# MLP behind attention on one core: blocks of 256 tokens, six of eight pairs of feature tiles of the second layer by Strassen's seven products, h read from PSUM

### What is the reference?

```python
def _moe_ref(x, w_in, w_out) -> np.ndarray:      # x 2304 x 512, w_in 512 x 2048, w_out 2048 x 512
    h = x @ w_in
    sp = np.where(h > 20.0, h, np.log1p(np.exp(np.minimum(h, 20.0))))
    g = h * np.tanh(sp)
    return (g @ w_out).astype(np.float32)
```

### What does the change do?

All blocks have 256 tokens, nine of them, with four chunks of 1024 columns each (four feature tiles x 256 tokens). The 16 feature tiles of the second layer are taken as eight pairs ("twins"). For twins 0 and 1 the product of gates (256 tokens x 256 features) and weights (256 x 512) is formed as before, by four products of 512 columns. For twins 2 to 7 it is formed as a 2x2x2 block product with seven products of 256 columns, from sums of gates, which VectorE makes in every chunk but the first, and from sums of weights, which are made once by VectorE and GpSimd. Its seven results are collected in PSUM over a block, and `sum_y` on VectorE combines them into the output in place of ScalarE's copies. h isn't copied any more: cap and gate read PSUM, and `hidden` waits for the gate of two chunks ahead. `gh` and `gl` have one slot for each twin of a chunk in place of three slots for chunks. `x_rec` now shares its place with `y_sb`.

In the diff, lines of "..." also stand where removed lines are left out.

```diff
-TB = 512
-NB = 5
+TB = 256
+NB = TOKENS // TB
 KC = DM // P
 FT = DF // P
-W_FIRST = 4
...
+CHUNKS = 4
+TWINS = FT // 2
+PLAIN = 2
+HALF_T, HALF_M = TB // 2, DM // 2
+BY_VECTOR = (2, 3, 4, 5)
+BY_POOL = (6, 7)
+PRODUCTS = ((0, 0, (2, 0)), (2, 2, (0, 0)), (3, 6, (1, 0)), (1, 1, (3, 0)), (6, 3, (0, 1)), (4, 4, (3, 1)), (5, 5, (2, 1)))
+ORDINARY = ((0, 0, 0), (2, 2, 0), (1, 0, 1), (3, 2, 1))
...
         wout_hi = sb2("wout_hi", [P, FT, DM], F32R)
...
+        t_hi = sb2("t_hi", [P, TWINS - PLAIN, 3, HALF_M], F32R)
+        with ExitStack() as early_sums:
+            t_raw = early_sums.enter_context(nc.sbuf_tensor("t_raw", [P, TWINS - PLAIN, 3, HALF_M], F32))
+        t_lo = sb2("t_lo", [P, TWINS - PLAIN, 3, HALF_M], F32R)
+        m_sb = sb2("m_sb", [P, 2, CHUNKS * TB])
+        s_sb = sb2("s_sb", [P, 2, 3, HALF_T])
+        gh = sb2("gh", [P, 2, 7, HALF_T], F32R)
+        gl = sb2("gl", [P, 2, 7, HALF_T], F32R)
         ps_h = top.enter_context(nc.psum_tensor("ps_h", [P, 4, 512], F32))
...
+        def hidden_banks(c):
+            return ps_h[:, 2 * (c % 2):2 * (c % 2) + 2, :].rearrange("p a b -> p (a b)")
+        def gates(c):
+            return m_sb[:, c % 2, :].rearrange("p (q j i t) -> p q j i t", q=2, j=2, i=2)
         block = top.enter_context(nc.Block())
...
+                        rows = src[e:e + 1, :, a - zero:z - zero]
+                        sp.dma_start(x_rec[e * D:e * D + D, :, a - first_token(b):z - first_token(b)],
+                                     rows.to_broadcast([D, KC, z - a])).then_inc(r_loaded, 16)
             def store_r(late, e):
                 sp.wait_ge(rt_taken, 2 * late + 2)
@@ -491,10 +488,10 @@
                 sp.dma_start(dst[e, :, FULL:S], src[8 * pairs:9 * pairs, e * D:e * D + D]).then_inc(r_stored, 16)
             def store_y(b):
...
+                for t in range(2):
+                    sp.wait_ge(y_taken, 2 * b + t + 1)
...
+                if b > 0:
+                    pool.wait_ge(h_done, CHUNKS * b)
                 for k in range(KC):
                     src, hi, lo = x_raw[:, k, :], xb_h[:, k, :], xb_l[:, k, :]
                     nc.gpsimd.tensor_scalar(hi, src, 1.0, 1.0, ALU.mult, ALU.mult).then_inc(xb_hi, 1)
-                    pool.wait_ge(xb_hi, KC * (b - 1) + k + 1)
+                    pool.wait_ge(xb_hi, KC * b + k + 1)
                     nc.gpsimd.tensor_tensor(lo, src, hi.bitcast(F32), ALU.subtract).then_inc(xb_split, 1)
...
+            def weights_of(n, twin):
+                a1, a2, b1, b2 = raw_twin(twin)
+                t1, t2, t4 = [t_raw[:, twin - PLAIN, j, :] for j in range(3)]
+                nc.gpsimd.tensor_tensor(t1, a2, a1, ALU.subtract).then_inc(p_sums, 1)
+                pool.wait_ge(p_sums, 4 * n + 1)
+                nc.gpsimd.tensor_tensor(t2, b2, t1, ALU.subtract).then_inc(p_sums, 1)
+                nc.gpsimd.tensor_tensor(a2, b2, a2, ALU.subtract).then_inc(p_sums, 1)
+                pool.wait_ge(p_sums, 4 * n + 3)
+                nc.gpsimd.tensor_tensor(t4, b1, t2, ALU.subtract).then_inc(p_sums, 1)
+                pool.wait_ge(p_sums, 4 * n + 4)
+                f = slice(2 * twin, 2 * twin + 2)
+                nc.gpsimd.tensor_scalar(wout_hi[:, f], wout_raw[:, f], 1.0, 1.0, ALU.mult, ALU.mult).then_inc(p_hi, 1)
+                nc.gpsimd.tensor_scalar(t_hi[:, twin - PLAIN], t_raw[:, twin - PLAIN], 1.0, 1.0, ALU.mult,
+                                        ALU.mult).then_inc(p_hi, 1)
+                pool.wait_ge(p_hi, 2 * n + 2)
+                nc.gpsimd.tensor_tensor(wout_lo[:, f], wout_raw[:, f], wout_hi[:, f].bitcast(F32),
+                                        ALU.subtract).then_inc(p_ready, 1)
+                nc.gpsimd.tensor_tensor(t_lo[:, twin - PLAIN], t_raw[:, twin - PLAIN],
+                                        t_hi[:, twin - PLAIN].bitcast(F32), ALU.subtract).then_inc(p_ready, 1)
...
             step(15, 1)
             step(16, 0)
+            scale_x(1)
             pool.wait_ge(w_out_loaded, 16 * FT)
             for e in range(2):
                 pool.wait_ge(pv_done[e], PAIRS)
-            for c in range(W_FIRST, 8):
-                split_w_out(c)
+            weights_of(0, BY_POOL[0])
             split_x(1)
-            for c in range(8, FT):
-                split_w_out(c)
+            weights_of(1, BY_POOL[1])
             for b in range(2, NB):
+                scale_x(b)
                 split_x(b)
...
             def hidden(b, c):
...
+                if isinstance(b, int) and b == 0:
+                    if c == 1:
+                        for e in range(2):
+                            pe.wait_ge(x_taken[e], PAIRS)
+                    elif c > 1:
+                        pe.wait_ge(g_mul, c - 1)
+                else:
+                    pe.wait_ge(g_mul, chunk_at(b, c) - 1)
+                for j in range(4):
+                    f = 4 * c + j
+                    o = hidden_banks(c)[:, j * TB:(j + 1) * TB]
+                    if isinstance(b, int) and b == 0:
+                        pe.wait_ge(w_in_split, f + 1)
+                    for k in range(KC):
+                        if f == 0:
+                            pe.wait_ge(xb_split, KC * b + k + 1)
+                        wh, wl = win_hi[:, k, f * P:f * P + P], win_lo[:, k, f * P:f * P + P]
+                        nc.tensor.matmul(o, wh, xb_h[:, k, :], start=(k == 0), stop=False)
+                        nc.tensor.matmul(o, wh, xb_l[:, k, :], start=False, stop=False)
+                        mm = nc.tensor.matmul(o, wl, xb_h[:, k, :], start=False, stop=(k == KC - 1))
+                mm.then_inc(h_done, 1)
+            def wait_weights(twin):
+                if twin < PLAIN:
+                    pe.wait_ge(w_ready, twin + 1)
+                elif twin in BY_VECTOR:
+                    pe.wait_ge(w_ready, PLAIN + 2 * (BY_VECTOR.index(twin) + 1))
+                else:
+                    pe.wait_ge(p_ready, 2 * (BY_POOL.index(twin) + 1))
+            def multiply(o, q, gate, twin, weight, width, start, stop):
+                g_h, g_l = gh[:, q, gate, :], gl[:, q, gate, :]
+                w_h, w_l = [weight_at(twin, weight, width, hi) for hi in (True, False)]
+                nc.tensor.matmul(o, g_h, w_h, start=start, stop=False, skip_group_check=True)
+                nc.tensor.matmul(o, g_h, w_l, start=False, stop=False, skip_group_check=True)
+                return nc.tensor.matmul(o, g_l, w_h, start=False, stop=stop, skip_group_check=True)
             def project(b, c):
...
+                for q in range(2):
+                    twin = 2 * c + q
+                    pe.wait_ge(g_split, 2 * chunk_at(b, c) + q + 1)
+                    if isinstance(b, int) and b == 0:
+                        if twin == 0:
+                            pe.wait_ge(rt_taken, 4)
+                        wait_weights(twin)
+                    elif twin == 0:
+                        pe.wait_ge(y_taken, 2 * b)
+                    if twin < PLAIN:
+                        for gate, weight, bank in ORDINARY:
+                            mm = multiply(ps_y[:, bank, :], q, gate, twin, weight, DM,
+                                          twin == 0 and weight == 0, False)
                     else:
...
+                        for gate, weight, (bank, half) in PRODUCTS:
+                            mm = multiply(ps_y[:, bank, half * HALF_M:(half + 1) * HALF_M], q, gate, twin, weight,
+                                          HALF_M, twin == PLAIN and bank > 1 and half == 0, twin == TWINS - 1)
+                    mm.then_inc(projected, 1)
...
             hidden(0, 0)
             turn_reciprocals(1, 1)
-            for c in range(1, 4):
+            hidden(0, 1)
+            for c in range(2, CHUNKS):
                 hidden(0, c)
...
+                project(0, c - 2)
+            def one_block(b):
+                for c in range(CHUNKS):
+                    hidden(b, c)
+                    if c < 2:
+                        project(b - 1, c + 2)
+                    else:
+                        project(b, c - 2)
+            one_block(1)
             with pe.Fori(2, NB) as b:
                 one_block(b)
-            project(NB - 1, 7)
+            for c in range(2, CHUNKS):
+                project(NB - 1, c)
         def pt_place(e, kts, half):
@@ -987,55 +990,44 @@
             for n in range(PAIRS + 1):
                 step(n, n % 2)
...
             def tanh_softplus(b, c):
-                m = m_sb[:, c % 2, :]
-                act.wait_ge(cap_done, chunks_until(b) + c + 1)
+                m, g = m_sb[:, c % 2, :], chunk_at(b, c)
+                act.wait_ge(cap_done, g + 1)
                 nc.scalar.activation(m, m, ACT.Exp).then_inc(exp_m, 1)
-                act.wait_ge(exp_m, chunks_until(b) + c + 1)
+                act.wait_ge(exp_m, g + 1)
                 nc.scalar.activation(m, m, ACT.Ln, bias=1.0).then_inc(ln_m, 1)
-                act.wait_ge(ln_m, chunks_until(b) + c + 1)
```

(207 more changed lines are left out.)

191 lines of the change are left out of this document (23 added, 168 removed).

### What did one profiled run look like?

How to read it: one execution, slowest core, us unless ns; L and a number is a source line. 1 busy time by engine, 2 the same in 40 slices (tenths; PEclk the granted TensorE clock), 3 DMA queues, 4 the chain that set the end, 5 groups by cost and what they waited for, 6 DMA issues and landing times.

```text
span 625.3 us, 12063 instructions
## 1 busy us (share of the span) xinstructions
PE 616.8 (99%) x4596; PEld 474.8 (76%) x4596; DVE 333.4 (53%) x577; ACT 431.6 (69%) x699; POOL 262.1 (42%) x220
## 2 busy tenths in 40 slices
PE   8899999999999999999999999999999999999997
PEld 5566666666666689888888888888888888888886
DVE  6687887878878765644433424343243435243342
ACT  5687887877878848848665388666486664687563
POOL 3768787877878399990001530004320006000000
PEclk9899999999999999999999999999999999999999
DMA  5777776777766760500000330000510000100001
GB/s 194 187 224 229 207 222 190 219 229 230 206 188 188 196 176 2 134 18 18 0 1 0 106 97 1 0 1 0 134 67 0 0 0 0 67 0 1 0 0 67
DMA packets 40832, 59.40 MB, mean 95 GB/s; under 512 B 4816, under 2 KB 24912, under 8 KB 40784
## 3 DMA queue, kind: packets, MB, share of 16 engines
q1 hardware_dynamic: 40784, 58.76, 32.1%
HBM read 42.60 MB, written 9.51 MB: 83 GB/s over the span
## 4 chain that ended last, share of the span: by engine, by line
PE 96%; DMA 2%; POOL 1%; DVE 0%; SPq 0%; issue 0%; ACT 0%; POOLq 0%
PE ps_s L754 13%; PE ps_s L682 12%; PE ps_y L858 11%; PE ps_h L835 11%; PE ps_y L857 11%; PE ps_h L834 11%; PE ps_h L833 11%; PE ps_y L859 10%; PE ps_t L722 6%; DMA raw_b<-qk_in 1%; POOL wout_raw L547 1%; PE ps_t L740 1%; DMA qk_b<-qk_a 1%; POOL qk_a L555 0%; DVE raw_b L1050 0%; DVE qk_a L1053 0%
## 5 line engine op out<-in xcount | busy, mean ns | idle before, releaser
L1151 DVE TENSOR_TENSOR h_sb<-h_sb,m_sb 128x1024 f32<-128x1024 f32 x36 | 48.9, 1358 | 145.4 <-ACT m_sb L1005 145.4
L1084 DVE TENSOR_SCALAR_CACHE_REDUCE minus_s<-ps_s 128x576 f32<-128x576 f32 x144 | 106.1, 754 | 29.9 <-PE ps_s L682 27.5
L858 PE MATMUL ps_y<-wout_lo,gh 128*128 128x512 f32 x288 | 113.0, 392 | 0.0
L857 PE MATMUL ps_y<-wout_hi,gh 128*128 128x512 f32 x288 | 112.7, 391 | 0.0
L859 PE MATMUL ps_y<-wout_hi,gl 128*128 128x512 f32 x288 | 112.3, 390 | 0.0
L835 PE MATMUL ps_h<-xb_h,win_lo 128*128 128x512 f32 x256 | 100.8, 394 | 0.0
L994 ACT ACTIVATE h_sb<-ps_h 128x512 f32<-128x512 f32 x72 | 41.9, 595 | 85.2 <-PE ps_h L835 84.8
L834 PE MATMUL ps_h<-xb_l,win_hi 128*128 128x512 f32 x256 | 100.4, 392 | 0.0
L833 PE MATMUL ps_h<-xb_h,win_hi 128*128 128x512 f32 x256 | 99.6, 389 | 0.0
L682 PE MATMUL ps_s<-qk_b,qk_a 64*128 64x288 f32 (+1 forms) x320 | 95.1, 427 | 4.2 <-DMA qk_b<-qk_a 3.1
L933 ACT ACTIVATE prob<-minus_s,neg_max 128x576 f32<-128x576 f32 x128 | 97.7, 767 | 0.2 <-DVE minus_s L1084 0.2
(11 more groups left out here) (78 smaller groups left out, 1075.8 us busy)
## 6 DMA issues: line engine op xcount, KB each, us to landing
raw_b<-qk_in SPq DMA_DIRECT2D x15, 576.0 KB, 5.0
start_t<-qk_in SPq DMA_DIRECT2D x14, 576.0 KB, 5.2
v_st<-v_in SPq DMA_DIRECT2D x32, 160.0 KB, 3.8
x_transposed<-xt SPq DMA_DIRECT2D x64, 72.0 KB, 4.0
y_out<-y_sb SPq DMA_DIRECT2D x18, 256.0 KB, 2.0
qk_b<-qk_a SPq DMA_DIRECT2D x30, 144.0 KB, 2.6
win_raw<-w_in SPq DMA_DIRECT2D x16, 256.0 KB, 5.2
wout_raw<-w_out SPq DMA_DIRECT2D x16, 256.0 KB, 5.3
```

The source lines that it names most:

```text
L857: nc.tensor.matmul(o, g_h, wout_hi[:, f, :], start=(f == 0), stop=False)
L858: nc.tensor.matmul(o, g_h, wout_lo[:, f, :], start=False, stop=False)
L1084: nc.vector.tensor_scalar(minus_s[:, ring(word)], ps_s[:, score_buf(word, m, p), :, 0:SIDE], -1.0, None, ALU.mult, ALU.min, accum_out=neg_ ...
L1151: nc.vector.tensor_tensor(h_sb[:, c % 2, :], h_sb[:, c % 2, :], m_sb[:, c % 2, :], ALU.mult).then_inc(g_mul, 1)
```

### How long did it take before?

| | before |
|---|---|
| median of 3 runs | 627.24 us |
| span of the profiled execution | 625.3 us |
| TensorE busy (matmuls) | 616.8 us, 99% |
| TensorE weight loads busy | 474.8 us, 76% |
| VectorE / ScalarE / GpSimd busy | 333.4 / 431.6 / 262.1 us |
| share of TensorE in the chain that ended last | 96% |
| granted TensorE clock over the last 38 of the span's 40 slices | 0.9 of full speed or more |

### What happened to the run time?

Change in run time: +1.7%.

The changed kernel took 636.58 us as the median of 4 runs (635.83 to 638.29), against 626.48 us for the kernel before beside it: a ratio of 1.0167 (95% interval 1.0139 to 1.0194). The forecast was 619 us. The loss is clear of the noise, though under 2%; by that line it is the "same" of the forecast, which had a chance of 0.08.

The account below looks back on a forecast made before the run. The prediction took TensorE to bound the MLP. From 627.2 us it took off 18.5 and added 2 (split of x), 4 (start), 2 (last gates) and 3 (tail sums): 619.7, called 619 us, between 612 and 628.

Parts of the forecast that it names:

- the "same" of the forecast: Whole kernel: one of three outcomes for its time, with chances faster 0.85, same 0.08, slower 0.07.
- Six pairs by 21 matmuls of 256 columns in place of 12 of 512 save 18.5 us: Second layer: each Strassen pair saves 1.5 matmuls of 512 columns, 81 over six pairs and nine blocks, 18.5 us.
- Halving the width costs nothing: MLP matmuls: 256 columns take 113.3 ns against 228.4 ns for 512, the weight load stays hidden, and only columns count.
- the 228.4 ns: MLP on TensorE: time per matmul of 512 columns, from 394 matmuls in 90 us between 345 and 435 us.
- VectorE stays under 42 us a block, so the steady state is TensorE's: Steady state: VectorE's sums of 26,400 columns take at most 35 us a block, under TensorE's 41.8 us.
- The rival: Steady state: VectorE's short dependent operations leave TensorE some 3 us idle a block, 27 us in all, about 638 us; slower 0.07.
- The start gives back 4 us: Block 0: the third chunk waits for the first gate, behind the weight splits, about 4 us beyond two chunks of cover.
- The edges at the end and GpSimd's split of x: End and block starts: 2 us for single-slot gates, 3 us for sums in the tail, 2 us for the split.
- The sums behind the last matmul: Tail: the chain of sums adds 3 us behind the last matmul, where the tail was 3.1 us.
- The wait of the last pairs: End of the MLP: the last pairs wait for single-slot gates, about 2 us.
- The split: GpSimd's split of x: 5 to 6 us of work covered by only about 4.8 us of matmuls; 2 us over eight blocks.

### Why was the prediction wrong?

The forecast was 619 us and faster; the kernel took 636.6 us where 626.5 us stood before, 1.7% slower. The main cause: the Strassen products take some 18 us of matmuls off TensorE, as they should, and some 30 us are given back (between the two traces 2.3 us of that come back, as the MLP began earlier). Half of the 30, 15 us, lies in the first two blocks: TensorE waits 10.8 us there, mostly for gates that VectorE makes late, and the clock falls to half around two of the waits, 4 us more. The largest single piece is GpSimd's making of sums and parts of weights beside VectorE: with this work left out for one pair of feature tiles the kernel took 629.0 us in place of 636.6, at the same instructions on VectorE. The rest is a slower distance between matmuls of 256 columns (6.8 us), a wait at the end with its drop of the clock (4.7 us), small waits for x (1 us), and the sums behind the last matmul (2.7 us). A projection below is the second layer of one chunk.

- **"Six pairs by 21 matmuls of 256 columns in place of 12 of 512 save 18.5 us": right in the main.** With ordinary products in the same structure a block took 44.8 us, with Strassen's 42.8, 18 us over nine blocks. Of these 2.0 us a block 1.8 lie in the projections; 0.2 lie in the first layer, whose matmuls are the same in both and only stood a little further apart in one. In total the two kernels were level (636.5 and 636.6 us), since the sums that the products need cost as much at the start and the end.

- **"Halving the width costs nothing": the step that failed in the steady state.** The 113.3 ns came from 54 starts in the later part of the 256-token block of before. The first 48 matmuls of that same block run at 117.8 ns, and the whole block, 192 matmuls in 22.4 us, gives 116.8 with its short stops. In the changed kernel the projections run at 118 to 119 ns and half of the chunks at 117.8. A block takes 42.8 us, not 41.8. Over the MLP the distances are 6.8 us which the sum had at zero. (A small part of the 1 us is in the 228.4 ns: 394 matmuls touch the window of 90 us, the first and last of them only in part. From start to start it is 229.3 ns, or 42.0 us a block.) The kernel with ordinary products took 636.5 us, and of its 10.7 us over the one before 7 us are longer distances.

- **"VectorE stays under 42 us a block, so the steady state is TensorE's": right.** From 345 to 435 us TensorE was busy throughout and VectorE for 69.7 of 90 us. The rival, in which VectorE's short operations leave TensorE 3 us idle in every block, didn't come; it named nearly the right time, 638 us, for a wrong reason.

- **"The start gives back 4 us": the term that was most mis-sized.** TensorE waited 10.8 us there, and ran at half of the clock behind two of the waits, some 4 us more. The wait that the 4 us were for, of the third chunk of h for the first gate, did come and took 3.9. What the sum left out are two waits in block 1, 2.7 and 3.0 us, small ones of 1.0, and the clock. It had no term for GpSimd's weight work. That work ran beside casts and subtractions of VectorE: a cast of 512 columns took 2.61 us, 0.43 elsewhere. Without one pair's work on GpSimd both waits of block 1 were gone. For the first of them the hold-up of VectorE is the cause. For the second it is argued only in part, as GpSimd's weights for that pair were themselves ready just 1.4 us before the gates were, and 1.4 us after TensorE had come to need them. The length of the cast agrees with the Trainium skill, "SBUF — State Buffer", section "Who interferes with whom": VectorE and GpSimd share a pair of SBUF ports, a cast in a two-port mode takes it, and who comes second is blocked for the whole instruction of the other. Here the cast ended at 274.62 us, 0.28 us behind the GpSimd operation that had begun 0.24 us before it.

- **The clock wasn't in the sum at all.** Behind the wait of 3.9 us the granted clock stood at half, 1.2 GHz, until 243.4 us, and matmuls of 256 columns started every 213 ns. The same came behind the waits of 2.9 us in block 1 and at the end. It cost 5.7 us in three places. The length of a wait alone doesn't tell whether a drop follows. With ordinary products a wait of 2.7 us at the start had none; with the weight work of six pairs left out, one of 2.7 us at the start had none and one of 2.7 us at the end had one.

- **The edges at the end and GpSimd's split of x: about right.** The sums behind the last matmul were put at 3 us and cost 2.7. The wait of the last pairs was put at 2 us and was 3.1, and 1.6 more by the clock. The split was put at 2 us over eight blocks. Its waits were 1.0 us in the steady state and 0.5 in block 1, and the rest of each such chunk ran at the slower distance, 5.86 us for the chunk; with half of the low parts of x left out it took 5.44 us.

Would a better start have been enough? A third place in PSUM for h in block 0, so that its third chunk needn't wait for the first gate, alone gave nothing (636.1 us). All weight work of the six Strassen pairs left out, on all engines, gave 628.2 us. Only the two together came under before, at 623.7 us, and they leave work out that the kernel needs. Whether this weight work can be put where it holds up nobody wasn't tried.

### What carries over to other kernels?

When work is saved on the limiting engine in every pass of a loop, add up the first and the last pass by themselves: here nine blocks saved 18 us, and start, end and clock gave 22 us back. Charge work that an idle engine does to those it runs beside, and ask when its user will need it: GpSimd's weight work for one pair cost 7.6 us, through VectorE's casts and subtractions that it held up and perhaps through its own lateness. Read the rate of an instruction over the whole of a stretch and behind its waits: 54 starts in a row gave 113.3 ns, the first 48 of the same block 117.8.

### What did the runs show of the hardware?

- Matmuls of 256 columns in fp32r, each with its own weight load of 128 columns, have two steady distances between starts, 113.3 and 117.8 ns, each held over tens of matmuls. A wait in the first chunk of a block changed it from the first to the second, and without the wait all 48 stayed at the first. But in the block-0 stretch of the kernel before it was the other way round: 117.8 ns before a short stop at 231 us, 113.3 behind it. And in the kernel with ordinary products every chunk of the steady state ran at 117.8 ns (5.66 us) with no wait in it. What sets it in general is open. With 512 columns the distance was 229 to 231 ns.
- A VectorE cast of 512 columns from SBUF to SBUF took 0.43 us alone and up to 2.62 us beside a GpSimd tensor_tensor of 1024 columns; a subtraction of 512 columns with both inputs in SBUF took 0.69 us alone and up to 2.22. The GpSimd work isn't shown as a wait before the cast: the whole 2.2 us by which it is longer stand in the records as busy time of VectorE, so its 498 us of busy time are not all work.
